# Attention on one core: one rotation over three PSUM banks for transposed probabilities, bucket bits and spread inverses

## What was changed

`ps_t`'s two banks and `ps_r` become `turn[0]`, `turn[1]` and `turn[2]`. While the program is built, `turns()` walks through all that TensorE writes there, in its order, and gives each use the bank whose last holder is read earliest by `read_at` (the tile, and the place within that tile's work on VectorE or ScalarE). `bank_read` makes TensorE wait for the reader of that holder alone. In the last head, from tile 3 on, only banks 0 and 1 are taken, because the MLP's first hidden tile is written to bank 2. The tail after the last head is as before. No matmul, copy or subtraction is added or removed, and their order on each engine stays.

```diff
--- before.py
+++ after.py
@@ -252,6 +252,49 @@
                 return 4 * PAIRS - 3 + 2 * (i - PAIRS + 2) + c
             return 4 * i + 5 + 3 * c
 
+        def tile_use(i, s, t, o):
+            return "tile", 2 * QT * i + QT * s + t, o
+
+        def bits_use(i, half):
+            return "bits", i, half
+
+        def inverse_use(i, c):
+            return "inverse", i, c
+
+        def read_at(use):
+
+            kind, n, part = use
+            if kind == "tile":
+                return n, 4 + part - (1 if n % QT == AWAY else 0)
+            if kind == "bits":
+                return 2 * QT * (n - 1) + (QT if part else 4) if n else -1, 2
+            return 2 * QT * (n + 1) + (QT + 1) * part + 1, 3
+
+        def turns():
+
+            holds, bank_of, held_by = [bits_use(0, 1), None, bits_use(0, 0)], {}, {}
+
+            def take(use, banks=(0, 1, 2)):
+                n = min(banks, key=lambda b: read_at(holds[b]) if holds[b] else (-2, 0))
+                bank_of[use], held_by[use] = n, holds[n]
+                holds[n] = use
+
+            for i in range(PAIRS):
+                for s in range(2):
+                    for t in range(QT):
+                        for o in range(2):
+                            take(tile_use(i, s, t, o), (0, 1) if last(i, s) and t >= EARLY[0] else (0, 1, 2))
+                        if t == s and i:
+                            take(inverse_use(i - 1, s))
+                        if s == 0 and t in (2, 5) and i < PAIRS - 1:
+                            take(bits_use(i + 1, t // 5))
+                        if last(i, s) and t == EARLY[0] - 1:
+                            held_by["early"] = holds[2]
+            return bank_of, held_by
+
+        bank_of, held_by = turns()
+        turn = ps_t[:, 0, :], ps_t[:, 1, :], ps_r[:, :]
+
         def ahead(work, i, s, t):
 
             if t < QT:
@@ -420,12 +463,29 @@
             mm, tr = nc.tensor.matmul, nc.tensor.transpose
             ident = tab[:, 0:P]
 
-            def bit_sums(i, half, n, bank=ps_r):
+            def bank_read(use):
+
+                held = held_by[use]
+                if held is None:
+                    return
+                kind, n, part = held
+                if kind == "tile" and n % QT == AWAY:
+                    pe.wait_ge(pth_ok, 2 * n + part + 1)
+                elif kind == "tile":
+                    pe.wait_ge(ptl_ok, lows(n // QT, n % QT) + part + 1)
+                elif kind == "bits":
+                    pe.wait_ge(r_ok, bits_read(n, part))
+                else:
+                    pe.wait_ge(r_ok, inverse_read(n, part))
+
+            def bit_sums(i, half, n, bank=None):
 
                 if half == 0:
                     pe.wait_ge(qk_lo, 2 * i + n + 1)
-                if n == 0 and bank is ps_r and not opening(i):
-                    pe.wait_ge(r_ok, bits_read(i, half) - 1)
+                if bank is None:
+                    bank = turn[bank_of[bits_use(i, half)]]
+                    if n == 0:
+                        bank_read(bits_use(i, half))
                 hi, lo = ((q_hi, q_lo), (k_hi, k_lo))[n]
                 for m, (w, y) in enumerate(((0, hi), (0, lo), (1, hi))):
                     x = mm(bank[:, 0:HALF], pjm[:, 2 * n + w, :], y[:, half_cols[half]],
@@ -433,10 +493,11 @@
                 if n == 1:
                     x.then_inc(bit_mm, 1)
 
-            def spread_inverse(i, c, bank=ps_r):
-
-                if bank is ps_r:
-                    pe.wait_ge(r_ok, inverse_read(i, c) - 1)
+            def spread_inverse(i, c, bank=None):
+
+                if bank is None:
+                    bank = turn[bank_of[inverse_use(i, c)]]
+                    bank_read(inverse_use(i, c))
                 if c == 0:
                     pe.wait_ge(wide_ok, i + 1)
                 for m in range(OT):
@@ -464,14 +525,10 @@
                 n = (2 * i + s) * QT + t
                 pe.wait_ge(ex_ok, n + 1)
                 for o in range(2):
-                    if t == AWAY + 1:
-                        pe.wait_ge(pth_ok, 2 * n - 1 + o)
-                    elif not (first(i, s) and t == 0):
-                        pe.wait_ge(ptl_ok, lows(2 * i + s, t) - 1 + o)
-                    elif o == 0:
-                        pe.wait_ge(r_ok, 2)
+                    use = tile_use(i, s, t, o)
+                    bank_read(use)
                     for kt in range(OT):
-                        z = tr(ps_t[:, o, kt * P:(kt + 1) * P], prob[:, t % 3, (o * OT + kt) * P:(o * OT + kt + 1) * P],
+                        z = tr(turn[bank_of[use]][:, kt * P:(kt + 1) * P], prob[:, t % 3, (o * OT + kt) * P:(o * OT + kt + 1) * P],
                                ident)
                     z.then_inc(t_ok, 1)
 
@@ -506,7 +563,7 @@
                 warm_up(WARM[0])
                 pe.wait_ge(c_dve, SETUP)
                 for n in range(2):
-                    for half, bank in enumerate((ps_r, ps_t[:, 0, :])):
+                    for half, bank in enumerate((turn[2], turn[0])):
                         bit_sums(0, half, n, bank)
                 warm_up(WARM[1])
                 for t in range(3):
@@ -529,6 +586,8 @@
                     if s == 0 and t in (2, 3, 5) and not (i == PAIRS - 1):
                         for n in (range(2) if t == 5 else (t - 2,)):
                             bit_sums(i + 1, t // 5, n)
+                    if last(i, s) and t == EARLY[0]:
+                        bank_read("early")
                     if last(i, s) and t in EARLY:
                         hidden(0, 0, EARLY.index(t))
 
@@ -648,7 +707,7 @@
                 for o in range(2):
                     act.wait_ge(t_ok, 2 * (h * QT + t) + o + 1)
                     dst = by_key(y_a[:, o, :]) if t == AWAY else of_tile(pt_hi, t, o)
-                    fn(dst, by_key(ps_t[:, o, 0:HALF]), ACT.Copy).then_inc(pth_ok, 1)
+                    fn(dst, by_key(turn[bank_of[tile_use(i, s, t, o)]][:, 0:HALF]), ACT.Copy).then_inc(pth_ok, 1)
 
             def out_part(i, s, c):
 
@@ -819,7 +878,9 @@
         def _(dve):
             tt, stt = nc.vector.tensor_tensor, nc.vector.scalar_tensor_tensor
 
-            def bucket_bits(i, half, bank=ps_r):
+            def bucket_bits(i, half, bank=None):
+                if bank is None:
+                    bank = turn[bank_of[bits_use(i, half)]]
                 dve.wait_ge(bit_mm, 2 * i + half + 1)
                 if not opening(i) and half == 0:
                     dve.wait_ge(spread[0], DIST * i)
@@ -843,7 +904,7 @@
             def low_probs(i, s, t):
                 for o in range(2):
                     dve.wait_ge(pth_ok, 2 * ((2 * i + s) * QT + t) + o + 1)
-                    tt(of_tile(pt_lo, t, o), by_key(ps_t[:, o, 0:HALF]), of_tile(pt_hi, t, o).bitcast(F32),
+                    tt(of_tile(pt_lo, t, o), by_key(turn[bank_of[tile_use(i, s, t, o)]][:, 0:HALF]), of_tile(pt_hi, t, o).bitcast(F32),
                        ALU.subtract).then_inc(ptl_ok, 1)
 
             def out_sum(i, s, c):
@@ -854,7 +915,9 @@
                 mine = slice(D * s, D * s + D)
                 tt(x_f[mine, c, :], ps_o[mine, 0:HALF], o_part[mine, c, :], ALU.add).then_inc(xf_ok, 1)
 
-            def normalise(i, c, bank=ps_r):
+            def normalise(i, c, bank=None):
+                if bank is None:
+                    bank = turn[bank_of[inverse_use(i, c)]]
                 dve.wait_ge(bc_mm, 2 * i + c + 1)
                 dve.wait_ge(xf_ok, 2 * (2 * i + 1) + c + 1)
                 dve.wait_ge(xl_ok, 2 * i + c + 1)
@@ -881,8 +944,8 @@
                 nc.vector.tensor_scalar(kb[0:D, 0, :], k_lo[0:D, :].bitcast(F32), 1.0, None,
                                         ALU.mult).then_inc(part_dve, 1)
                 dve.wait_ge(tab_ld, 16)
-                bucket_bits(0, 0)
-                bucket_bits(0, 1, ps_t[:, 0, :])
+                bucket_bits(0, 0, turn[2])
+                bucket_bits(0, 1, turn[0])
                 row_max(0, 0, 0)
                 row_max(0, 0, 1)
```

## What the kernel has to compute

```python
def attn(q, k, v, proj):                      # (2, 8, 768, 64) each, proj (64, 6)
    q_bits = (q @ proj > 0); k_bits = (k @ proj > 0)
    mask = bucket(q_bits)[:, :, :, None] == bucket(k_bits)[:, :, None, :]
    scores = np.where(mask, q @ k.T / sqrt(D), -1e9)
    a = np.exp(scores - scores.max(-1))
    return (a / (a.sum(-1) + 1e-9)) @ v

x = attn(...).transpose(0, 2, 1, 3).reshape(1536, 512)
h = x @ moe_w_in;   x = (h * np.tanh(softplus(h))) @ moe_w_out          # 512 -> 2048 -> 512
h = x @ moe2_w_in;  x = (P(h) / (Q(h) + 1e-6)) @ moe2_w_out             # P cubic, Q quadratic in |h|
```

## Baseline

| | |
|---|---|
| median of 3 runs | 764.96 us (764.04 to 765.82) |
| profiled execution, time | 764.56 us |
| its span | 762.7 us |
| TensorE matmul busy | 755.2 us (99%) |
| VectorE busy | 673.7 us (88%) |
| ScalarE busy | 578.1 us (76%) |
| GpSimd busy | 597.4 us (78%) |
| granted TensorE clock, mean | 0.999 |

### One profiled run, no edit

How to read it: one execution, slowest core, us unless ns; L and a number is a source line. 1 busy time by engine, 2 the same in 40 slices (tenths; PEclk the granted TensorE clock), 3 DMA queues, 4 the chain that set the end, 5 groups by cost and what they waited for, 6 DMA issues and landing times.

```text
span 762.7 us, 11615 instructions
## 1 busy us (share of the span) xinstructions
PE 755.2 (99%) x3816; PEld 648.1 (85%) x3816; DVE 673.7 (88%) x749; ACT 578.1 (76%) x1051; POOL 597.4 (78%) x506
## 2 busy tenths in 40 slices
PE   8999999999999999999999999999999999999998
PEld 5999999999998788888888888888788888888886
DVE  6899898898895999998988789989999899859984
ACT  6888888888885777686654767789888887768874
POOL 6678798788735999889876799979987687748874
PEclk9999999999999999999999999999999999999999
DMA  7645655764610133000000012211200100010001
GB/s 206 160 104 156 172 141 133 185 161 105 148 56 2 55 96 99 29 0 2 1 0 1 1 55 70 70 55 56 71 13 1 56 1 0 1 52 4 2 1 55
DMA packets 35243, 49.11 MB, mean 64 GB/s; under 512 B 3720, under 2 KB 20360, under 8 KB 35184
## 3 DMA queue, kind: packets, MB, share of 16 engines
q1 hardware_dynamic: 35184, 48.38, 23.5%
HBM read 26.42 MB, written 3.15 MB: 39 GB/s over the span
## 4 chain that ended last, share of the span: by engine, by line
PE 60%; POOL 4%; DVE 2%; issue 1%; ACT 1%; POOLq 0%
PE bank L566 10%; PE bank L567 10%; PE bank L568 10%; PE bank L593 6%; PE bank L594 5%; PE bank L595 5%; PE bank L601 5%; PE bank L603 5%; PE bank L602 5%; DVE bank L940 1%; POOL g_lo L1107 1%; POOL t_e L1099 1%; POOL t_g L1090 1%; POOL t_u L1085 0%; POOL t_g L1102 0%
## 5 line engine op out<-in xcount | busy, mean ns | idle before, releaser
L1107 POOL TENSOR_TENSOR g_lo<-t_g,g_hi 128x512 fp32r<-128x512 f32 x96 | 125.1, 1303 | 62.8 <-ACT g_hi L754 62.8
L929 DVE RECIPROCAL bank<-t_d 128x512 f32<-128x512 f32 x48 | 160.9, 3352 | 12.6 <-ACT t_d L728 12.6
L940 DVE RECIPROCAL bank<-t_e 128x512 f32<-128x512 f32 x48 | 160.8, 3351 | 1.5 <-POOL t_e L1099 1.5
L835 DVE TENSOR_SCALAR_CACHE_REDUCE prob<-ps_s 128x768 f32<-128x768 f32 x96 | 90.8, 947 | 8.6 <-PE ps_s L459 6.1
L846 DVE TENSOR_TENSOR pt_lo<-ps_t,pt_hi 128x384 fp32r<-128x384 f32 x160 | 81.7, 552 | 13.9 <-ACT pt_hi L651 13.2
L566 PE MATMUL bank<-x_hi,w_b 128*128 128x512 f32 x240 | 93.5, 390 | 0.4 <-DVE t_g L937 0.4
L567 PE MATMUL bank<-x_lo,w_b 128*128 128x512 f32 x240 | 93.4, 389 | 0.0
L568 PE MATMUL bank<-x_hi,w_b 128*128 128x512 f32 x240 | 93.4, 389 | 0.0
L633 ACT ACTIVATE prob<-prob,nmax 128x768 f32<-128x768 f32 x96 | 89.9, 937 | 2.7 <-DVE prob L835 2.3
L651 ACT ACTIVATE pt_hi<-ps_t 128x384 fp32r<-128x384 f32 x160 | 69.6, 487 | 26.9 <-PE ps_t L474 26.4
L474 PE MATMUL ps_t<-tab,prob 128*128 128x128 f32 x576 | 81.1, 276 | 1.1 <-DVE pt_lo L846 0.9
(11 more groups left out here) (135 smaller groups left out, 2059.3 us busy)
## 6 DMA issues: line engine op xcount, KB each, us to landing
w_raw<-moe_w_in_dram SPq DMA_DIRECT2D x32, 256.0 KB, 2.7
w_raw<-moe_w_out_dram SPq DMA_DIRECT2D x32, 256.0 KB, 2.7
q_raw<-q_dram SPq DMA_DIRECT2D x8, 384.0 KB, 4.6
k_raw<-k_dram SPq DMA_DIRECT2D x8, 384.0 KB, 4.8
v_raw<-v_dram SPq DMA_DIRECT2D x8, 384.0 KB, 5.1
out_dram<-w_raw SPq DMA_DIRECT2D x12, 256.0 KB, 2.2
qb<-q_hi SPq DMA_DIRECT2D x15, 192.0 KB
qa<-q_hi SPq DMA_DIRECT2D x15, 192.0 KB
```

The costliest lines, as they stand in the source:

```text
L835: nc.vector.tensor_scalar(prob[:, t % 3, :].rearrange("p (o k) -> p o k", o=2), ps_s[:, t % 2, :, 0:HALF], MASKED, FAR, ALU.min, ALU.min, ...
L929: nc.vector.reciprocal(inverse[:, :], t_d[:]).then_inc(rc_ok, 1)
L940: nc.vector.reciprocal(inverse[:, :], t_e[:, j, :]).then_inc(rc_ok, 1)
L1107: tt(g_lo[:, f % 4, :], t_g[:, f % 2, :], g_hi[:, f % 4, :].bitcast(F32), ALU.subtract).then_inc(gl_ok, 1)
```

## Timing with the edit

The kernel needs nearly the same time, 0.18% less.

The kernel after takes 763.55 us, median of 12 runs (762.70 to 765.08), beside 764.91 us for the kernel before on the same chip (764.04 to 765.82): ratio 0.9982, 95% interval 0.9974 to 0.9990. That is 1.4 us less, clear of the measurement's uncertainty and about a third of the 4 us forecast.

A forecast was written before the change was run, and what follows sets the result against it. The prediction took TensorE to bound the attention stage: of some 13.5 us at stake the third bank removes perhaps 8 us, half is given back, so 4 us of 765 net, giving 761.0 us, range 754.5 to 765.5.

The forecast's parts named there:

- TensorE bounds the stage: Attention stage, where the change acts: TensorE sets the pace, busy all 28.00 us of a 28 us stretch; VectorE 25.1 to 25.3.
- Faster, and a time between 754.5 and 765.5 us: Whole kernel: 761.0 us predicted, range 754.5 to 765.5; chances 0.70 faster, 0.20 same within 0.2%, 0.10 slower.
- 4 us less: Whole kernel: net gain of 4 us of 765, all in the attention stage and nothing in the two layers behind.
- the stake: TensorE's transposes in the attention stage: some 13.5 us at stake, 8.9 us before weight loads plus 4.7 us inside tiles.
- the case at 157 us: Timeline of one tile's transposes: weight load starts at 156.99 after 0.24 us without work, behind VectorE's read ending near 156.83.
- Seven of twelve tiles get a bank freed, so they gain: Tiles of a pair: a third bank is free for about seven of twelve, removing perhaps 8 of 13.5 us at TensorE.
- No new wait appears: TensorE's bits and inverses: they take banks whose last reader the old order had already waited for, so no wait is added.
- Of what TensorE gains half is given back, since VectorE's reads keep their order: VectorE's reads stay behind row maxima of 0.95 us and ScalarE's exponentials wait for them: net half, 4 us.

## Looking back

### Why the size was wrong: a small stake, and one wait handed on

**The main cause.** The third bank could only remove the time for which TensorE's transposes were really late, and that was 515 ns a pair, 4.1 us in eight pairs, in three of twelve tiles. The change removed 390 ns of it, at tile 2 of head 0 and tile 5 of head 1. It handed 234 ns back at tile 1 of head 0, which now starts late because TensorE arrives earlier and VectorE doesn't. The pair went from 27.906 to 27.752 us, and the kernel from 764.91 to 763.55 us (ratio 0.9982, 0.9974 to 0.9990). With the free choice of bank kept for those two tiles alone the ratio was the same, 0.9979 (0.9969 to 0.9989).

A late start is measured here against the usual spacing: when nothing is late, a tile's first transpose starts 0.18 us after the start of the matmul before it, and its first and sixth are 0.54 us apart (behind a transpose of the inverse, 0.11 in place of 0.18 us).

**TensorE bounds the stage: right.** What the change took from its late starts (515 to 340 ns a pair, 175 ns) is, to 22 ns, what the pair became shorter (153 ns); the bit sums, which start later by 0.03 us a pair, account for about that much.

**Faster, and a time between 754.5 and 765.5 us: right. 4 us less: wrong**, by a factor of three. The range is 11 us wide, so that the time fell into it says little. The step that failed is the stake, the time at TensorE that more banks could save. The prediction took the 8.9 us of idle time before the transposes' weight loads as lost, and added 0.1 us inside about half of the tiles, 4.7 us. Measured against the usual spacing, the starts were late by 0.18 us a pair, 1.5 us in all, and the insides by 0.33 us a pair, 2.6 us in all, in three tiles of twelve and not in half. The stake was 4.1 us, not 13.5. (This is eight times a middle pair; with the first and last pair as they are it was 4.6 us between 20 and 244 us, and 2.9 us in the kernel after.) A weight load runs ahead of its matmul, so a late load first uses up that lead. The prediction read the case at 157 us. The weight load and the matmul just before it there, in the kernel before:

```profile
156.56 0.19 PEld L459 LDWEIGHTS ps_s<-ka,qa 128*128 128x128 f32 x1
...
156.73 0.34 PE L459 MATMUL ps_s<-ka,qa 128*128 128x384 f32 x1
```

This load is 0.17 us ahead of its matmul. The first load of the transposes, at 156.99 after 0.24 us of idle time, is only 0.03 us ahead of its own at 157.02. That matmul starts 0.29 us behind the one before it (157.02 - 156.73), where 0.18 us is usual: 0.11 us were lost, and not 0.24. The change itself shows the difference: the loads' idle time fell by about 3 us and the span by 1.2 us.

The same spacing shows how little was left. The pair before took 27.91 us and 0.52 us of that were delays of the transposes, so without them it would have taken 27.4 us. By these spacings that is the most that any number of banks could give with this order of work, if no other wait took their place. The Trainium skill says, in Perfetto Trace Analysis, Identifying the Most-Contended Engine, that the busy share of matmuls is a poor measure of how near TensorE is to its limit, and names the share of its peak arithmetic and the busy share of weight loads instead. The first half agrees with this trace: TensorE's 28.00 of 28 us in the kernel before still hid 0.5 us of late starts a pair. As to the loads, their 26.93 of 28 us (160 to 188 us) would leave 1.07 us open, and about half of that was late starts.

**Seven of twelve tiles get a bank freed, so they gain: half right.** They do get one, but four of the seven had not waited before and a fifth by 20 ns: the reads of the tile before were over in time when TensorE came. With the free choice in all tiles but the two that waited, the late starts were 489 ns a pair, against 515 before, and the usual pair (the middle values of its intervals from tile to tile, added) took 27.84 us, against 27.85, and the mean pair 27.87 against 27.91. The time of that kernel beside the kernel before, 0.9990 (0.9981 to 0.9999), can't by itself tell no gain from a share of the gain.

**No new wait appears: wrong in effect.** Bits and inverses wait for nothing new, as was said. But tile 1 of head 0 had a late start of 0 ns before and 234 ns after. It is the tile at which the inverse holds the third bank, so it still follows the reads of tile 0, and VectorE reaches those behind an output sum (0.56 us) and a row maximum (0.96 us). The time that TensorE had gained since tile 2 of the pair before is mostly given up there.

**Of what TensorE gains half is given back, since VectorE's reads keep their order: right.** The prediction kept 4 of some 8 us. Measured, 390 ns a pair were gained and 175 ns kept in the transposes, 3.1 and 1.4 us in eight pairs, and VectorE's queue is what the returned wait follows. Of the stake 1.4 of 4.1 us came through, and the prediction had 4 of 13.5, so the stake was three times too large, while the share removed (0.6, measured 0.76) and the share of that kept (0.5, measured 0.45) were near. No row gave these two shares, so that they came near is in part luck.

**What stands behind.** With VectorE's work cut by about 0.3 us a pair just before those reads (an output sum over 64 of its 384 columns), the delay of tile 1 fell from 338 to 99 ns a pair, and the kernel took 763.32 us against 764.88 us before on the same chip (0.9979, 0.9970 to 0.9988). That is no better than the same cut at a place where nobody waits (763.11 us, 0.9976). The sums for the bucket bits of the next pair then waited in every one of six pairs for `k_lo`, the low part of the next pair's keys, which GpSimd makes; their matmuls started late by 1.06 us in all, against 0.34 us in the kernel after. In one and the same pair the load for the bit sums of the keys started 0.28 us after `k_lo` was over in the kernel before, 0.07 us after it in the kernel after, and 0.06 us after it with the cut, where it waits. GpSimd had worked with no gap above 0.1 us for 13 us up to there. Over five of the six pairs this distance was 0.28 to 0.30 us in four and 0.07 us in one before the change, and 0.05 to 0.07 us after it. So the loads of the kernel after stand at GpSimd's limit already: before the change TensorE had 0.2 us of room to GpSimd in most pairs, and the change used it up. The limit holds for the 13 us from tile 3 of head 1, for whose copy by ScalarE GpSimd waits in most pairs, to tile 3 of head 0 of the next pair. All three late tiles lie in between, so by these distances it caps what a change to the banks, or to VectorE's reads, can give there. It doesn't account for everything: of the 239 ns a pair that the cut won at tile 1 the bit sums lost 120 ns, the mean pair became 67 ns shorter, and the rest is open. What the order would give with GpSimd's split made shorter or earlier as well was not tried.

**Not measured.** That the stake is 4.1 us is read from spacings in the trace. Both runs in which VectorE took the low part from SBUF, and so left the banks alone, slowed VectorE (800.33 us for all tiles, 770.77 us for tile 0 of head 0 alone), so no run shows the kernel free of these waits.

### What to carry to other kernels

Price a wait of TensorE by the starts of its matmuls against their usual spacing, tile by tile; idle time of the weight loads overstates it (here, in the same six pairs, 6.3 us of it stood for 1.1 us of late starts). Before a buffer is added, list which tiles really wait: a freed buffer helps only there, and the time gained is owed again at the next place that follows the same slower engine. Where several engines are near full, look up how much margin the other inputs of the bounding engine have, since a change of one resource can bring little more than that.

### What the runs showed of the hardware

A VectorE subtraction of 128 x 384 took 548 ns (middle value) with one input in PSUM and one in SBUF, and 1,181 ns (middle value of 14) with both in SBUF, at a place where GpSimd is nearly always at work. The five of them in the whole kernel during which no GpSimd instruction ran took 553 ns on average. In the timeline of one slow case (the kernel whose tile 0 takes its low part from SBUF), VectorE and GpSimd:

```profile
185.97 1.02 POOL L1090 TENSOR_TENSOR x_lo<-y_f,x_hi 128x384 fp32r<-128x384 f32 x1
...
185.98 1.42 DVE L908 TENSOR_TENSOR pt_lo<-pt_hi 128x384 fp32r<-128x384 f32 x1
```

GpSimd's instruction starts 0.01 us earlier and takes its usual 1.02 us; VectorE's starts with it and lasts 1.42 us, its own 0.55 us and most of the other's. In one pair of the same kernel the order was the other way:

```profile
128.79 0.56 DVE L908 TENSOR_TENSOR pt_lo<-pt_hi 128x384 fp32r<-128x384 f32 x1
128.80 1.42 POOL L1090 TENSOR_TENSOR x_lo<-y_f,x_hi 128x384 fp32r<-128x384 f32 x1
```

VectorE's instruction started 0.01 us ahead and took its usual time, and GpSimd's took 1.42 us in place of 1.02. In these two cases the one that started first took its usual time and the other paid. The Trainium skill states this in SBUF — State Buffer, Who interferes with whom: a VectorE instruction with two SBUF inputs contends with a GpSimd instruction that reads SBUF, and one with at most one SBUF input, outside the modes that use both ports, doesn't. The trace agrees: with one input in SBUF the time stayed at 548 ns.
